# Attention pieces moved to other engines and other places, and two output products accumulated among the first h products

## What was changed

In the first phase, these operations move:

- the exponentials of q and k of batch `n`, and the subtractions of their maxima, all run in the body of batch `m` around the o products; before, units 1 and 2 of k and q ran in the next body, ahead of the gelu of v;
- `lo_x_tail` (a copy) moves from VectorE to ScalarE, and `sum_q(a, 0)` stands ahead of `lo_x(m, 2)`, `sum_q(a, 1)` ahead of `lo_x(m, 3)`;
- the buffer `kvn` goes: kv is normalised in place in PSUM;
- for batch 0, the lo halves of `w_in` move from VectorE to GpSimd, those of `w_sg` and `w_out` from GpSimd to VectorE, as does the subtraction of the maximum from k of batch 1.

In the second phase, the output products `d = 0` and `d = 1` of batch 0 are cut into pieces of one h tile each. The pieces stand among the h products of batch 0 from tile 4 on, and after them; the h products of batch 1 follow in groups.

```diff
-            def y_unit(b, par, d):
-                if isinstance(b, int) and b == 0:
-                    if d == 0:
+            def y_part(b, par, d, fs):
+                if fs[0] == 0:
+                    if b == 0 and d == 0:
                         e.wait_ge(w2_lo, len(W2))
-                    if d == 0:
                         e.wait_ge(o_half, B * DT - 1)
-                    elif d == 1:
+                    elif b == 0 and d == 1:
                         e.wait_ge(o_half, B * DT)
-                if d >= 2 or not (isinstance(b, int) and b == 0):
-                    e.wait_ge(y_copied, b * DT + d - 1)
-                for f in range(F2T):
+                    else:
+                        e.wait_ge(y_copied, b * DT + d - 1)
+                for f in fs:
                     if d == 0:
                         e.wait_ge(hg_lo, b * F2T + f + 1)
                     mm = both_halves(y_sets[d % 2], [w2out[h][:, f, d * P:(d + 1) * P] for h in (0, 1)],
                                      [hg[par][h][:, f, :] for h in (0, 1)], f == 0, f == F2T - 1)
-                mm.then_inc(y_done, 1)
+                if fs[-1] == F2T - 1:
+                    mm.then_inc(y_done, 1)
+
+            def y_unit(b, par, d):
+                y_part(b, par, d, list(range(F2T)))
 
...
-            for f in range(F2T):
+            def first_y(f):
+                y_part(0, 0, 0, [f])
+                y_part(0, 0, 1, [f])
+
+            for f in range(F2T - 1):
                 h_unit(0, f)
-            step(0, 0)
+                if f >= 4:
+                    first_y(f - 4)
+            h_unit(0, F2T - 1)
+            first_y(3)
+            first_y(4)
+            h_unit(1, 0)
+            for f in range(5, F2T):
+                first_y(f)
+            for f in range(1, 4):
+                h_unit(1, f)
+            y_unit(0, 0, 2)
+            for f in range(4, F2T):
+                h_unit(1, f)
+            y_unit(0, 0, 3)
             step(1, 1)
...
-                    e.activation(kv[0][at, :, at], kvn[at, :, :], ACT.Identity).then_inc(kv_hi, 1)
+                    e.activation(kv[0][at, :, at].rearrange("p (a b) n -> p a b n", a=2), kv_sums[at, :, :, at],
+                                 ACT.Identity).then_inc(kv_hi, 1)
...
+            def lo_x_tail(b):
+                e.wait_ge(x_lo, b * DT + DT)
+                e.activation(x_tail[:, :, TAIL:P], xT[1][:, :, TF:T], ACT.Identity).then_inc(x_tail_lo, 1)
...
                 hi_late(W_SG, w_sg_raw, w_sg_hi[0], 0)
                 hi_late(W_SG, w_sg_raw, w_sg_hi[2], 2)
-                hi_late(W_OUT, w_out_raw, w_out_hi, 0)
 
             def body(m, a, n):
 
...
 
                 hi_x(m, DT - 2)
                 if start:
-                    exp_q(a, 0)
-                elif a is not None:
-                    exp_q(a, 1)
+                    for u in range(NU):
+                        exp_q(a, u)
                 hi_x(m, DT - 1)
                 hi_x_tail(m)
+                lo_x_tail(m)
                 if start:
-                    exp_k(a, 0)
                     hi_late(W_SG, w_sg_raw, w_sg_hi[1], 1)
-                    exp_q(a, 1)
-                if a is not None:
-                    exp_q(a, 2)
-                    exp_k(a, 1)
-                    exp_k(a, 2)
-                if start:
+                    hi_late(W_OUT, w_out_raw, w_out_hi, 0)
                     hi_late(W_OUT, w_out_raw, w_out_hi, 1)
+                    for u in range(NU):
+                        exp_k(a, u)
                 gelu_v(m, 0)
                 gelu_v(m, 1)
...
                 if n is not None:
                     exp_q(n, 0)
-                    exp_k(n, 0)
+                    exp_q(n, 1)
                 if a is None:
                     e.wait_ge(sg_done, B * FT)
                     hi_w2(W2_LATE)
...
                     if a is not None and d >= 2:
                         hi_x(a, d - 2)
                     store_x1(m, d)
+                    if n is not None and d >= 1:
+                        exp_k(n, d - 1)
                     if a is None and d == 1:
                         hi_x2(0)
+                if n is not None:
+                    exp_q(n, 2)
 
...
-            step(0, 0)
+            copy_y(0, 0)
+            copy_y(0, 1)
+            for f in range(4):
+                tile_steps(1, 1, f)
+            copy_y(0, 2)
+            for f in range(4, F2T + 2):
+                if f == F2T - 1:
+                    hi_x2(2)
+                tile_steps(1, 1, f)
+            copy_y(0, 3)
...
+            def sub_second_k(u):
+                t, n, rows = UNITS[u][0], len(UNITS[u]), rows_of(u)
+                e.wait_ge(kmax_in, 16)
+                e.wait_ge(k_in, 32)
+                e.tensor_tensor(kn[0:rows, t:t + n, :], kn[0:rows, t:t + n, :],
+                                kmax_all[0:rows, :].unsqueeze(1).to_broadcast([rows, n, D]), ALU.add).then_inc(k_sub, 1)
 
...
-                if not (isinstance(b, int) and b == 0):
-                    e.wait_ge(kv_lo, 2 * b)
                 for h in HALVES:
                     at = slice(h * HD, (h + 1) * HD)
                     scale = krec[at, :].rearrange("p (a b) -> p a b", a=2).unsqueeze(3).to_broadcast([HD, 2, 2, HD])
-                    e.tensor_tensor(kvn[at, :, :].rearrange("p (a b) n -> p a b n", a=2), kv_sums[at, :, :, at], scale,
-                                    ALU.mult).then_inc(kv_norm, 1)
+                    e.tensor_tensor(kv_sums[at, :, :, at], kv_sums[at, :, :, at], scale, ALU.mult).then_inc(kv_norm, 1)
...
-            def lo_x_tail(b):
-                if not (isinstance(b, int) and b == 0):
-                    e.wait_ge(o_done, b * DT)
-                e.wait_ge(x_lo, b * DT + DT)
-                e.tensor_copy(x_tail[:, :, TAIL:P], xT[1][:, :, TF:T]).then_inc(x_tail_lo, 1)
 
...
                 sum_q(0, 1)
                 sum_q(0, 2)
+                lo_q(0, 0)
                 finish_kv(0)
-                lo_q(0, 0)
+                lo_q(0, 1)
                 lo_kv(0)
-                lo_q(0, 1)
-                lo_w(0)
                 lo_q(0, 2)
                 lo_q(0, 3)
                 lo_q(0, 4)
                 max_k(1, 0)
                 lo_x(0, 0)
-                lo_w(1)
                 lo_x(0, 1)
                 max_k(1, 1)
-                lo_w(2)
+                lo_w_sg(0)
+                lo_w_sg(2)
                 max_q(1, 0)
-                lo_w(3)
-                lo_w_sg(2)
+                max_q(1, 1)
+                max_q(1, 2)
 
             def body(m, a, n):
 
...
                     if a is not None:
                         lo_q(a, j)
 
-                lo_x(m, DT - 2)
                 if a is not None and not start:
                     sum_q(a, 0)
-                lo_x(m, DT - 1)
-                lo_x_tail(m)
+                lo_x(m, DT - 2)
                 if start:
-                    max_q(a, 1)
-                    max_q(a, 2)
                     sum_q(a, 0)
-                    lo_w_sg(1)
                 if a is not None:
                     sum_q(a, 1)
+                lo_x(m, DT - 1)
+                if a is not None:
                     sum_q(a, 2)
+                if start:
+                    for u in range(NU):
+                        sub_second_k(u)
+                    lo_w_sg(1)
+                    lo_w_out(0)
+                    lo_w_out(1)
                 moments(m, 0)
                 tile(0)
                 sum_tail(m)
...
                 lo_g(m, FT - 1)
                 if n is not None:
                     max_q(n, 0)
+                    max_q(n, 1)
+                    max_q(n, 2)
                 if a is None:
                     lo_w2(W2_LATE)
                 add_x(m, 0)
...
                 add_x(m, 3)
                 if a is not None:
                     lo_x(a, 1)
-                if n is not None:
-                    max_q(n, 1)
-                    max_q(n, 2)
 
             first_attention()
             body(0, 1, 2)
...
                 e.tensor_tensor(kn[0:rows, t:t + n, :], kn[0:rows, t:t + n, :],
                                 kmax_all[0:rows, :].unsqueeze(1).to_broadcast([rows, n, D]), ALU.add).then_inc(k_sub, 1)
 
-            def lo_w_sg(n):
-                src, hi, lo, place = W_SG[n]
-                e.wait_ge(w_sg_hi[n], 1)
-                e.tensor_tensor(lo, place, f32(hi), ALU.subtract).then_inc(w_sg_lo[n], 1)
-
-            def lo_w_out(n):
-                src, hi, lo, place = W_OUT[n]
-                e.wait_ge(w_out_hi, n + 1)
-                e.tensor_tensor(lo, place, f32(hi), ALU.subtract).then_inc(w_out_lo, 1)
+            def lo_w(d):
+                src, hi, lo, place = W_IN[d]
+                e.wait_ge(w_hi, d + 1)
+                e.tensor_tensor(lo, place, f32(hi), ALU.subtract).then_inc(w_lo, 1)
 
 
             def inverse_deviation(b, u):
...
                     sub_q(0, u)
                 for u in range(NU):
                     scale_q(0, u)
```

(38 more changed lines are left out.)

## The computation

```python
# attention: batch 8, 8 heads, 576 tokens, head width 64
q_s = exp(q - max(q, axis=-1)); q_s = q_s / (sum(q_s, axis=-1) + 1e-9)   # over the head width
k_s = exp(k - max(k, axis=2));  k_s = k_s / (sum(k_s, axis=2) + 1e-9)    # over the tokens
kv = einsum('bhsd,bhse->bhde', k_s, v)
x = einsum('bhsd,bhde->bhse', q_s, kv)          # then laid out as (8, 576, 512)

# first block: w_in (512, 1024), w_sg (576, 576), w_out (512, 512)
h = gelu_tanh(x @ w_in)
u, v = h[..., :512], h[..., 512:]
v_n = (v - mean(v)) / sqrt(var(v) + 1e-6) * g_ln
v_s = einsum('ts,bsd->btd', w_sg, v_n) + b_sg[None, :, None]
x = x + (u * v_s) @ w_out

# second block: w_in2 (512, 1024), conv_w (3, 1024), w_out2 (1024, 512)
h = maximum(x @ w_in2, 0)
conv_out = sum over k of conv_w[k] * (h shifted by k - 1 tokens)
y = (h * sigmoid(conv_out)) @ w_out2
```

## Baseline

| what | before |
|---|---|
| three timed executions | 1028.55, 1032.10, 1032.27 us; median 1032.1 us |
| profiled execution | 1030.43 us, its span 1028.6 us |
| TensorE busy with matmuls / weight loads | 952.0 us (93%) / 923.5 us (90%) |
| VectorE / ScalarE / GpSimd busy | 641.5 us (62%) / 375.8 us (37%) / 351.7 us (34%) |
| mean granted TensorE clock | 0.96 |

### One profiled run, no edit

The page is one execution under the profiler, slowest core; times in us unless marked ns, Lnnn a source line. Parts: engine busy times, 40 slices in busy tenths (PEclk is TensorE's granted clock), DMA queues, the critical chain, the costliest instruction groups (busy, mean ns, idle before and its releaser), DMA issues.

```text
span 1028.6 us, 16010 instructions
## 1 busy us (share of the span) xinstructions
PE 952.0 (93%) x6652; PEld 923.5 (90%) x6652; DVE 641.5 (62%) x941; ACT 375.8 (37%) x552; POOL 351.7 (34%) x224
## 2 busy tenths in 40 slices
PE   5759979979899799799799998999999999999998
PEld 4649979879799699799799998999999999999998
DVE  7874674764765756747634769765656565656560
ACT  3442342342342432423422535343434343434341
POOL 4454353443433443534520413322222222222230
PEclk8779989989989899899899998999999999999999
DMA  9703405205115025042021240102020202020001
GB/s 300 244 6 102 145 12 141 94 25 176 47 38 186 24 53 194 11 105 86 11 78 47 88 158 6 56 22 75 19 79 15 82 12 82 12 82 12 36 13 57
DMA packets 49911, 77.92 MB, mean 76 GB/s; under 512 B 4272, under 2 KB 22704, under 8 KB 48944
## 3 DMA queue, kind: packets, MB, share of 16 engines
q1 hardware_dynamic: 45232, 67.48, 20.8%
q10 hardware_dynamic: 4608, 9.44, 2.4%
HBM read 56.97 MB, written 18.89 MB: 74 GB/s over the span
## 4 chain that ended last, share of the span: by engine, by line
PE 78%; DVE 10%; POOL 4%; ACT 3%; issue 3%; DMA 0%; ACTq 0%; POOLq 0%; DVEq 0%
PE psum L417 68%; PE psum L409 4%; PE psum L475 3%; POOL plain_arena L1365 2%; DVE split_arena L1088 2%; PE psum L556 1%; PE psum L451 1%; DVE plain_arena L1018 1%; DVE plain_arena L1160 1%; ACT L764 1%; POOL plain_arena L1372 1%; DVE split_arena L1179 1%; DVE split_arena L1079 1%; ACT plain_arena L764 1%; POOL plain_arena L1401 1%
## 5 line engine op out<-in xcount | busy, mean ns | idle before, releaser
L417 PE MATMUL psum<-split_arena 128*128 128x288 f32 x5568 | 777.3, 301 | 58.4 <-ACT plain_arena L764 43.0
L417 PEld LDWEIGHTS psum<-split_arena 128*128 128x128 f32 x5568 | 763.1, 193 | 66.1 <-ACT plain_arena L764 46.3
L1452 POOL TENSOR_TENSOR plain_arena<-plain_arena 128x576 f32<-128x576 f32 x64 | 107.6, 1681 | 294.5 <-ACT plain_arena L930 294.5
L1302 DVE TENSOR_SCALAR plain_arena<-plain_arena 128x576 f32<-128x576 f32 x64 | 39.9, 623 | 113.7 <-ACT plain_arena L924 113.7
L1307 DVE SCALAR_TENSOR_TENSOR plain_arena<-plain_arena 128x576 f32<-128x576 f32 x64 | 97.1, 1517 | 2.2
L409 PE MATMUL psum<-split_arena 128*128 128x512 f32 x384 | 95.6, 400 | 0.1
L1401 POOL TENSOR_TENSOR plain_arena<-plain_arena 128x576 f32<-128x576 f32 x32 | 47.5, 1484 | 132.8 <-DVE plain_arena L1143 132.8
L409 PEld LDWEIGHTS psum<-split_arena 128*128 128x128 f32 x384 | 72.0, 193 | 14.4 <-DVE split_arena L1079 0.4
L924 ACT ACTIVATE plain_arena<-psum 128x576 f32<-128x576 f32 x64 | 41.4, 649 | 93.9 <-PE psum L417 59.3
L1360 POOL TENSOR_TENSOR plain_arena<-plain_arena 128x1024 f32<-128x1024 f32 (+1 forms) x24 | 39.3, 1653 | 87.0 <-DVE plain_arena L1010 87.0
L930 ACT ACTIVATE plain_arena<-plain_arena 128x576 f32<-128x576 f32 x64 | 43.7, 682 | 51.4 <-DVE split_arena L1312 44.7
(11 more groups left out here) (77 smaller groups left out, 813.8 us busy)
## 6 DMA issues: line engine op xcount, KB each, us to landing
x_dram<-plain_arena ACTq DMA_DIRECT2D x32, 288.0 KB, 2.1
plain_arena<-x_dram SPq DMA_DIRECT2D x8, 1152.0 KB, 5.6
outT<-plain_arena SPq DMA_DIRECT2D x32, 288.0 KB, 2.1
plain_arena<-in_v SPq DMA_DIRECT2D x32, 256.0 KB, 3.2
plain_arena<-in_kT SPq DMA_DIRECT2D x7, 1152.0 KB, 9.2
plain_arena<-in_k SPq DMA_DIRECT2D x7, 1024.0 KB, 5.6
plain_arena<-in_q SPq DMA_DIRECT2D x7, 1024.0 KB, 5.9
plain_arena<-in_w_in SPq DMA_DIRECT2D x8, 512.0 KB, 5.5
```

The costliest lines, as they stand in the source:

```text
L417: mm = e.matmul(out[:, h, 0:NH], stat[s], mov[m][:, h * NH:(h + 1) * NH], start=first and n == 0, stop=last and n == 2, skip_group_check=True)
L1452: e.tensor_tensor(gt[:, f % 2, :], gt[:, f % 2, :], hp[:, f % 2, 1:T + 1], ALU.mult).then_inc(hg_full, 1)
```

## Timing with the edit

Run time went down by 3.6%.

| | before | after |
|---|---|---|
| median of the timed executions | 1031.5 us (four) | 995.2 us (985.6 to 999.5, four) |
| ratio, 95% interval | | 0.964, 0.957 to 0.971 |
| profiled execution, its span | 1030.4, 1028.6 us | 996.0, 994.2 us |
| TensorE busy with matmuls | 952.0 us | 941.5 us |
| mean granted TensorE clock | 0.96 | 0.986 |

The kernel is faster by 36 us, inside the forecast range of 968 to 996 us but near its upper edge. The four executions after lie 14 us apart, and one of them, 999.5 us, lies outside that range. Those of every other kernel here lie at most 4 us apart.

The account below looks back on a forecast made before the run. TensorE, busy 93% of the span, was taken as the bound, its idle time and slow-clock work to be won: 33.1 + 12.6 + 5 + 1 - 1 = 50.7 us, so 1032.1 - 50.7 = 981.4 us; range 968 to 996 us.

Parts of the forecast that it names:

- The six gaps: TensorE's idle time ahead of the u products, batches 1 to 6: closes nearly fully, 43.0 - 9.9 = 33.1 us won.
- The clock behind the gaps: First 24 matmuls after each gap, 5.34 us against 3.19 us later on: 2.1 us back per gap, six times 12.6 us.
- Batch 0: Gap of 9.9 us ahead of batch 0's u products, with VectorE the limit: half taken, 5 us won.
- The cost at the x products: add_x on VectorE, sharing its time with more work on GpSimd: 1 us lost.
- the way to a slower kernel: Exponentials of k between hi copies of x stall TensorE some 10 us per body; about 1045 us, chance of slower 0.02.
- The second phase: Wait of 4.9 us for the next batch's x goes, a wait for w_out2 opens earlier: 1 us won.
- one new wait, for the last chunk of w_out2: Second phase, first output pieces: VectorE finishes that chunk about 4 us after the fourth h product, a wait of nearly that.
- the old wait of 4.9 us for batch 1's x: Second phase, TensorE's wait for the next batch's x: 4.9 us, goes as the two output products fill it.

## Afterwards

### Why the range held, and which steps of the prediction missed

**The main cause.** Before, TensorE stood still ahead of the u products in seven bodies, 43.0 us in all, because the gelu of v stood on ScalarE behind exponentials of k that waited for subtractions on GpSimd. The change moves that work of k into the body before. With only this move made (units 1 and 2 of k, from batch 2 on) the kernel took 995.9 us, 0.966 of before, against 995.2 us for the whole change. The six gaps of 5.5 us are gone in both. That the two times agree does not mean that the rest of the change does nothing: against the kernel with only this move, the whole change wins 12.3 us up to the tail product of batch 1, loses 6.0 us over the five periods behind it and 6.3 us in the second phase. That work of k is not the only way to shorten the chain: with only the copy of the tail moved from VectorE to ScalarE the gaps were 4.1 us and the kernel took 1018.7 us, and with those two units of k put back but all else changed they were 1.5 us and it took 1003.6 us in its one execution. The parts shorten one chain, so what they are worth alone does not add up.

**The six gaps: right.** The forecast was 33.1 us for closing them. From the start of the tail product to the first u matmul the body of batch 2 took 7.5 us before (276.85 to 284.34) and 1.8 us after (256.97 to 258.78), 5.7 us less, six times 34 us.

**The clock behind the gaps: right in kind, mis-sized.** The forecast was 2.1 us per gap, 12.6 us in all, because matmuls behind a gap ran slowly. These are the stretches around the first u product in the kernel before, then after, then with the tail's copy alone moved (stretch, its length, busy us of TensorE with its matmuls, granted clock, share and GB/s of the DMA):

```profile
284.00:290.00 6.00, 5.66 (x28) 0.59 0.00 0
```

```profile
258.00:264.00 6.00, 5.72 (x43) 1.00 0.00 0
```

```profile
278.00:284.00 6.00, 5.56 (x24) 0.52 0.00 0
```

Before, the granted clock behind a gap of 5.5 us was 0.59, that is mostly the lower of the two levels, 1.2 GHz of 2.4; with a gap of 4.1 us it was 0.52; after the change it was 1.00. This agrees with what the Trainium skill says in "TensorE: Matmul & The Clock Gate", section "What's actually happening", that the array's clock falls to half rate when the engine has been idle and comes back with activity. From the first u matmul to the next kv product it was 5.2 to 5.4 us before and 3.6 us after in the bodies of batches 1 to 6, together 10 us less. The 2.1 us were the difference of two times for 24 matmuls and left out the wait of 0.3 us for the gelu of the tail that stands there now. The gap of 1.5 us, with k put back, left the clock at 1.00.

**Batch 0: right in direction, less than half the size.** The forecast took half of the gap of 9.9 us, 5 us. These are the u products behind that gap, before and then after:

```profile
69.45 5.42 PE L417 MATMUL psum<-split_arena 128*128 128x288 f32 x24 [9.89 <-ACT plain_arena L764]
```

```profile
56.46 4.72 PE L417 MATMUL psum<-split_arena 128*128 128x288 f32 x24 [3.33 <-ACT plain_arena L789]
```

The first u matmul came 13.0 us earlier: the tail product ahead of it 5.2 us earlier, at 51.0 us, and the time from there to the u matmul 5.4 us instead of 13.2 us. The u product itself took 0.7 us less. The lists of VectorE, GpSimd and ScalarE were changed together there, and no run took them apart; that the new split of work relieves VectorE's part of the chain is argued, not shown.

**The cost at the x products: a term mis-sized, 17 us instead of 1 us.** This is the largest miss. The prediction set 1 us for VectorE's additions to x and named an engine order (exponentials of k between the hi copies of x) only as the way to a slower kernel, with 10 us per body. Both act, at a smaller size: from the last sg matmuls to the tail product a body took 28.13 us before and 30.96 us after (batch 2), 2.8 us more in each of the six bodies that start a softmax. ScalarE had this in the changed kernel, with VectorE and GpSimd beside it:

```profile
235.09 7.01 POOL L1406 TENSOR_TENSOR plain_arena<-plain_arena 128x1024 f32<-128x1024 f32 x3
235.67 0.75 DVE L1193 TENSOR_TENSOR plain_arena<-psum,split_arena 128x576 f32<-128x576 f32 x1
...
236.46 2.18 DVE L1196 TENSOR_TENSOR plain_arena<-plain_arena,split_arena 128x576 f32<-128x576 f32 x1
239.04 1.06 ACT L736 ACTIVATE plain_arena<-plain_arena 128x1024 f32<-128x1024 f32 x1 [2.82 <-DVE plain_arena L1196]
240.13 0.65 ACT L762 ACTIVATE split_arena<-psum 128x576 fp32r<-128x576 f32 x1
```

ScalarE waits 2.82 us to issue the store of the second addition (L1196), then runs an exponential (L736, 1.06 us), and only then the hi copy of x (L762), which the lo half needs for which TensorE waits. With that exponential one place later TensorE's wait at the x product fell from 1.69 to 0.66 us, each period got 1.0 us shorter and the kernel took 990.9 us: 1.0 us of the 2.8 is ScalarE's order. The addition itself took 2.18 us instead of 0.76 us. An addition of the same size that reads one operand from PSUM (L1193) stayed at 0.75 us, though GpSimd worked beside it as well. This fits the Trainium skill, "SBUF — State Buffer", section "SBUF: two separate sides": a VectorE operation with two inputs in SBUF and a GpSimd operation that reads SBUF take turns at a shared pair of ports, each holding it for its whole instruction. By that rule, the trace agrees: 2.18 us against 0.76 us with two SBUF inputs, 0.75 us with one. With two of the three parts of k put back into the next body, and so off GpSimd and ScalarE here, the stretch took 29.6 us, 1.4 us less, and two further waits of 0.40 and 0.47 us were gone; the wait of 1.69 us and the addition of 2.18 us stayed. So the work of k in this stretch is the cause of most of the loss, but how much of it goes by the slowed additions and how much by the exponentials in ScalarE's list is not shown: no run kept GpSimd free while the additions ran.

**The second phase: wrong sign, +6.3 us instead of -1 us.** The prediction saw one new wait, for the last chunk of w_out2, at about 4 us; it was 3.9 us, behind the fifth h product, where the first pieces stand, and not behind the fourth. It took the old wait of 4.9 us for batch 1's x as simply filled. What it missed is that pieces among the h products also move the end of the eighth h product back, and that the copies of batch 1's x wait for that end in the lists of ScalarE and VectorE, ahead of work on tiles 4 and 6 of batch 0. The profile after shows it (600 to 612 us):

```profile
604.60 2.41 ACT L832 ACTIVATE split_arena<-plain_arena 128x576 fp32r<-128x576 f32 x4 [3.63 <-PE psum L417]
605.32 2.77 DVE L1201 TENSOR_TENSOR split_arena<-plain_arena,split_arena 128x576 fp32r<-128x576 f32 x4 [5.98 <-ACT split_arena L832]
...
610.14 0.75 DVE L1346 TENSOR_TENSOR split_arena<-plain_arena,split_arena 128x576 fp32r<-128x576 f32 x1
...
610.94 1.33 PE L417 MATMUL psum<-split_arena 128*128 128x288 f32 x4 [4.84 <-DVE split_arena L1346]
```

VectorE stands idle for 5.98 us, then copies x, then runs tile 6's convolution, and reaches the lo half of tile 4 at 610.14 us; TensorE has waited 4.84 us for it. With the x copies one tile later this wait fell to two of 1.3 and 1.0 us, and the part of the span behind batch 7's tail product shrank by 4.4 us, from 472.5 to 468.1 us (992.5 us in all). With the second phase put back as it was, the kernel took 990.1 us and the part was 466.2 us, as before the change. So of the two halves of this change, the one in the second phase loses 6.3 us.

The same part before and then after (stretch, its length, busy us of TensorE with its matmuls, granted clock, share and GB/s of the DMA):

```profile
562.40:1028.60 466.20, 455.30 (x3385) 0.99 0.14 50
```

```profile
521.74:994.20 472.46, 456.97 (x3385) 0.99 0.14 49
```

The same 3385 matmuls took 1.7 us longer; the other 4.6 us are idle time. Before, one wait of 4.9 us had slow matmuls behind it (granted clock 0.77 over 11 us); after, two had, 0.70 over 6 us behind the wait of 3.9 us and 0.74 over 9 us behind that of 4.8 us.

**The sum.** Six gaps -34.1 us, the clock behind them -10.0 us, start and batch 0 -13.7 us, the x products +17.0 us, the second phase +6.3 us: -34.5 us, and the spans differ by 34.4 us. The gain of 50.7 us that was forecast was too high mainly by the last two of these: 16 us at the x products and 7 us in the second phase. Batch 0 gave some 9 us more than was taken, and the forecast had no figure for that part. Without it the kernel would have taken some 1004 us, outside the range of 968 to 996 us; so that the range held at 995.2 us was in part luck.

### What to carry to other kernels

Where an engine holds the bottleneck up, look at what stands ahead of its late instruction in its own list and whose result that waits for: here moving two units of one operand's softmax a body earlier, and nothing else, was worth 35 us, about as much as the whole change, whose other parts won and lost some 12 us each. Ask the same of the place that receives the moved work: each store, copy or exponential that is put ahead of a copy the bottleneck needs adds its own wait to it, and here an addition on VectorE with both inputs in SBUF took 2.18 us instead of 0.76 us beside elementwise work on GpSimd. And before filling a wait with other work on the bottleneck, check what hangs on the end of the work that is thereby pushed back.

### What the runs showed of the hardware

A gap of 1.5 us on TensorE between dense matmuls left the granted clock at 1.00, where gaps of 3.3, 4.1 and 5.5 us were followed by matmuls at the lower level (a mean of 0.69, 0.52 and 0.59 over the next 5 to 6 us). Behind the gaps of 4.1 us the 24 matmuls took 4.8 to 5.9 us, about as long as the 5.3 to 5.5 us behind those of 5.5 us, so the 1.4 us that the gaps got shorter gave nothing of the clock's cost back. A copy on VectorE of 128x256 elements, SBUF to SBUF, took 0.29 us undisturbed and 2.47 us when it started within a GpSimd subtraction, and ended 0.16 us behind it.
